# Rounding an angle in two VectorE passes instead of three, with the weights of the angle scaled by ScalarE

## What was changed

ACT multiplies the theta weights by 1/(2·pi) in place, before GpSimd splits them, so that the matmul's result is already in turns. DVE then adds the rounding constant in one pass and, in the second, takes it off and subtracts the angle, which leaves the fraction with its sign turned round. The scale of the sine changes sign; the cosine uses the absolute value.

```diff
@@ mixing_pool
             pool.wait_ge(ch_mm, CT * CHUNKS * LATE)
-            pool.wait_ge(theta_loaded, 16)
+            pool.wait_ge(theta_scaled, 1)
             split(wth[:, :, :], wtl[:, :, :], raw_theta, theta_split)
@@ rotation_scalar
-                nc.scalar.activation(trig[:, s, 1, :], frac[:, s, 0, :], ACT.Sin, scale=TWO_PI)
+                nc.scalar.activation(trig[:, s, 1, :], frac[:, s, 0, :], ACT.Sin, scale=-TWO_PI)
@@ rotation_vector
-                nc.vector.tensor_scalar(a, bank, 1.0 / TWO_PI, ROUND, ALU.mult, ALU.add).then_inc(round_step, 1)
-                dve.wait_ge(round_step, 2 * m + 1)
-                nc.vector.tensor_scalar(a, a, ROUND, None, ALU.subtract).then_inc(round_step, 1)
-                dve.wait_ge(round_step, 2 * m + 2)
-                nc.vector.scalar_tensor_tensor(f, bank, 1.0 / TWO_PI, a, ALU.mult,
-                                               ALU.subtract).then_inc(frac_ready, 1)
+                nc.vector.tensor_scalar(a, bank, ROUND, None, ALU.add).then_inc(round_step, 1)
+                dve.wait_ge(round_step, m + 1)
+                nc.vector.scalar_tensor_tensor(f, a, ROUND, bank, ALU.subtract, ALU.subtract).then_inc(frac_ready, 1)
@@ last_quarter_scalar
+            act.wait_ge(theta_loaded, 16)
+            nc.scalar.activation(raw_theta, raw_theta, ACT.Copy, scale=1.0 / TWO_PI).then_inc(theta_scaled, 1)
             act.wait_ge(cols_ready, 2)
```

More of the change, by code:

```diff
@@ L1277, in program @@
             "p (s r n) -> p s r n", s=2, r=2)
-        theta_loaded, ch_loaded = sem("theta_loaded"), sem("ch_loaded")
+        theta_loaded, theta_scaled, ch_loaded = sem("theta_loaded"), sem("theta_scaled"), sem("ch_loaded")
         tok_loaded = [sem(f"tok_loaded{s}") for s in range(2)]
```

## The program it belongs to

```python
theta = x @ w_theta                       # x: (2, 768, 512), w_theta: (512, 512)
cos_t, sin_t = (np.cos(theta), np.sin(theta))
zr, zi = x * cos_t, x * sin_t
y = np.einsum('ts,bsd->btd', w_tok_r, zr) + np.einsum('ts,bsd->btd', w_tok_i, zi)
u = x + y
return u + np.maximum(u @ w_ch, 0.0)
```

## The kernel as it stood

| | |
|---|---|
| median of 3 runs | 533.1 us (533.01 to 533.81) |
| profiled execution | 532.71 us, span 530.9 us, granted clock 1.00 |
| PE busy | 522.8 us (98%) |
| DVE, ACT, POOL busy | 261.7, 167.2, 185.0 us |
| rounding passes, 12 each: L1422, L1424, L1426 | mean 691, 802, 691 ns |
| L1424, shortest, median, longest | 427, 741, 1511 ns |
| split of the theta weights on GpSimd (L1339, L1342) | 1.92 us at 287.6, 4.61 us at 289.7 |
| ACT idle before its first tile of the last quarter (at 289.76) | 9.87 us |

### Profiler output for the unedited kernel

The page is one execution under the profiler, slowest core; times in us unless marked ns, Lnnn a source line. Parts: engine busy times, 40 slices in busy tenths (PEclk is TensorE's granted clock), DMA queues, the critical chain, the costliest instruction groups (busy, mean ns, idle before and its releaser), DMA issues.

```text
span 530.9 us, 8616 instructions
## 1 busy us (share of the span) xinstructions
PE 522.8 (98%) x3342; PEld 478.1 (90%) x3342; DVE 261.7 (49%) x666; ACT 167.2 (31%) x430; POOL 185.0 (35%) x165
## 2 busy tenths in 40 slices
PE   8999999999999999999999999999999999999997
PEld 7799799888998999989998899897899999999997
DVE  7855647556575362221322213456776578115054
ACT  6654344433543421111110011465645431000010
POOL 6693200000000001992003300132799797462600
DMA  7672134230220000252000200000032223433102
GB/s 236 234 259 85 42 123 145 84 90 1 89 67 21 1 0 1 79 159 81 0 1 0 90 0 1 0 2 0 1 89 60 59 70 96 133 90 115 34 31 89
DMA packets 24809, 36.65 MB, mean 69 GB/s; under 512 B 2240, under 2 KB 17600, under 8 KB 24768
## 3 DMA queue, kind: packets, MB, share of 16 engines
q1 hardware_dynamic: 24768, 36.09, 21.5%
HBM read 32.94 MB, written 3.15 MB: 68 GB/s over the span
## 4 chain that ended last, share of the span: by engine, by line
PE 84%; POOL 9%; DVE 3%; issue 2%; ACT 1%; DMA 0%; DVEq 0%; POOLq 0%; ACTq 0%
PE bank L1598 13%; PE bank L1214 13%; PE bank L1000 12%; PE bank L981 12%; PE bank L1232 11%; PE bank L1616 6%; POOL trig L1359 4%; PE bank L604 4%; PE bank L563 3%; PE bank L584 3%; POOL ring_l L1342 3%; PE bank L1450 3%; POOL ring_h L1339 2%; PE bank L890 1%; PE bank L530 1%
## 5 line engine op out<-in xcount | busy, mean ns | idle before, releaser
L981 PE MATMUL bank<-xnT,w1h 128*128 128x256 f32 x368 | 69.9, 290 | 0.0
L1214 PE MATMUL bank<-xnT,w1h 128*128 128x384 f32 x256 | 65.2, 335 | 0.0
L1598 PE MATMUL bank<-ring_h,z_hi 128*128 128x384 f32 x192 | 64.9, 338 | 0.1
L1598 PE MATMUL bank<-ring_h,z_lo 128*128 128x384 f32 x192 | 64.3, 335 | 0.0
L1598 PE MATMUL bank<-ring_l,z_hi 128*128 128x384 f32 x192 | 64.2, 334 | 0.0
L981 PEld LDWEIGHTS bank<-xnT,w1h 128*128 128x128 f32 x368 | 57.2, 191 | 2.3 <-issue 1.7
L1359 POOL TENSOR_TENSOR trig<-x,trig 128x512 f32<-128x512 f32 x24 | 32.8, 1387 | 67.6 <-ACT trig L1406 67.6
L882 POOL TENSOR_TENSOR rstd<-rtmp,minus_half 128x2 f32<-128x2 f32 x6 | 4.2, 697 | 137.7 <-DVE rtmp L853 137.7
L981 PE MATMUL bank<-xnT,w1l 128*128 128x256 f32 x184 | 51.9, 282 | 0.0
L1342 POOL TENSOR_TENSOR ring_l<-raw,ring_h 128x768 fp32r<-128x768 f32 x24 | 47.9, 1996 | 2.0
L512 ACT ACTIVATE sp_buf<-sp_buf,row_max 128x232 f32<-128x232 f32 (+1 forms) x96 | 44.3, 465 | 9.7 <-DVE row_max L456 9.7
(11 more groups left out here) (133 smaller groups left out, 1108.3 us busy)
## 6 DMA issues: line engine op xcount, KB each, us to landing
raw<-wtokT SPq DMA_DIRECT2D x24, 384.0 KB, 3.3
raw<-w SPq DMA_DIRECT2D x8, 1024.0 KB, 5.9
v_sb<-vwin SPq DMA_DIRECT2D x16, 256.0 KB, 2.8
q_sb<-qT SPq DMA_DIRECT2D x24, 128.0 KB, 3.6
outT<-out_sb SPq DMA_DIRECT2D x16, 192.0 KB, 1.9
k_sb<-kcols SPq DMA_DIRECT2D x16, 184.0 KB, 3.6
v_sb<-vwin SPq DMA_DIRECT2D x8, 192.0 KB, 4.1
k_sb<-kcols SPq DMA_DIRECT2D x8, 132.0 KB, 4.1
```

Source lines behind the costliest of these rows:

```text
L981: last = nc.tensor.matmul(bank_of(n)[:, 0:AN], wt[q][:, d, f * P:(f + 1) * P], xnT[:, AT * c:AT * c + AT, low, d, :], start=d == 0 and m = ...
L1214: last = nc.tensor.matmul(h_bank[f % 2][:, 0:CN], wt[slot][:, d, fs], tokens(low, d), start=first, stop=(d == DC - 1 and wt is w1l))
L1598: last = nc.tensor.matmul(bank, zt[b][:, s, r, ds], wt[j % RING][:, r, :], start=(s == 0 and r == 0 and m == 0), stop=(s == TILES - 1 and ...
```

## Expected

From 280 us on TensorE sets the time; two long waits (about 0.75 us each), a short one (0.25 us) and most of 0.5 us at the token split give 2.2 us off 533.1: 530.9 us, 8 in 10 between 530.2 and 532.2.

## Measured

New time over old: 0.9948, so faster.

The changed kernel took 530.71 us (median of 6 runs, 530.36 to 531.19), the kernel before 533.57 us in the same comparison (6 runs, 533.01 to 535.29). The ratio is 0.9948, with a 95% interval of 0.9936 to 0.9960. A second comparison, made later, gave 531.01 against 533.29 us, ratio 0.9951 (0.9938 to 0.9964). The profiled execution of after took 530.76 us, its span is 529.0 us and the granted clock 1.00.

The account below looks back on a forecast made before the run.

Parts of the forecast that it names:

- The main step: Tile at 372.8 us: taking out DVE's middle rounding pass lets TensorE's theta matmuls start 0.77 us earlier.
- TensorE is held by DVE's order of work: Before theta matmuls: DVE does three rounding passes, then the next transposed tile's low part, and only that releases TensorE.
- The terms of those waits: Waits before theta matmuls: two long ones give back about 0.75 us each, a short one 0.25 us.
- the short wait: One 0.5 us wait before a theta matmul, forecast to give back 0.25 us, the middle pass being quicker there.
- the two long waits: Two waits before theta matmuls, 1.7 us together, forecast to give back about 0.75 us each.
- GpSimd's token split: Two TensorE waits, 0.6 us, for GpSimd's split of token weights; earlier rotation was to remove most of 0.5 us.
- The other nine tiles give nothing: In nine tiles TensorE doesn't wait for the middle pass, so dropping it there was to gain nothing.
- The scaling is free: ACT's added 128x2048 pass over the theta weights should cost nothing, as GpSimd waits 46 us for TensorE before splitting them.
- The way to 535 us: Weights landing or scaled late hold the first theta matmul and ACT's next hidden tiles about 2 us; slower had chance 0.03.
- the sum of 2.2 us: Total forecast gain off 533.1 us, from the two long waits, the short wait and the token split.

## Review

### Why the prediction was right

The main cause: TensorE was the limit and lost time only where it waited for DVE and GpSimd, and the dropped pass stood in front of those waits. The stretch from the third quarter's first matmul to the last matmul fell from 306.33 to 304.07 us, 2.26 us, against a forecast of 2.2 us. With the two passes and unscaled weights it fell to 304.01 us; with the scaling and three passes it stayed at 306.43 us. The main step holds, and one side step failed: that nine of the twelve tiles give nothing.

- **TensorE is held by DVE's order of work.** The prediction said that the next theta matmul waits for the low part that stands behind the rounding passes. Two passes in only the three tiles with such a wait removed all of it: the last tile's theta matmuls began 188.91 us after the third quarter's start, against 190.65 before and 188.97 in the changed kernel. Computing that low part earlier, with all three passes kept, gained 1.07 us, so it's the time to the low part that counts, and not DVE's load. It gained less than the 2.26 us because ACT's high part then came last at one tile (0.68 us), and another 0.51 us went behind it, where TensorE waited again for GpSimd's split and before a transpose.
- **The terms of those waits.** It forecast 0.25, 0.75 and 0.75 us, 1.75 in sum. The theta matmuls of the last tile moved by 1.68 us. Right behind the waits the matmuls came 0.46, 0.73 and 0.70 us earlier, and 0.21 us of that was lost again further on. So the short wait was put too low, at half of what it gave: the middle pass took 0.43 us there and all of it came back. The middle pass took 0.70 and 0.74 us at the two long waits, and it was right to take it as it stood there.
- **GpSimd's token split.** It forecast that most of 0.5 us would go; 0.57 us went. That this comes from a shorter DVE chain was right, but looser than it sounded. Added to the three tiles above, two passes in tile 10 alone left a wait of 0.65 us, since a second chain through tile 11 was nearly as long; in tiles 10 and 11 both they left none. Without the three tiles, tiles 10 and 11 gained 0.14 us only. There a low part of DVE's began 0.14 us after an instruction of GpSimd's instead of together with it, and took 2.79 us instead of 1.22 us; that this is what cost the rest is read from the traces and wasn't tested. No term of the prediction has such a thing.
- **"The other nine tiles give nothing"** is the step that failed, although it cost the sum nothing. Two passes in those nine alone gained 0.84 us: 0.57 us at the token split, which the prediction had put under GpSimd and not under these tiles, and 0.27 us at tile 4's wait, because GpSimd's multiply then ended ahead of tile 4's middle pass, which fell from 0.70 to 0.43 us.
- **The scaling is free.** ACT did it in 1.91 us at 280.1 us, within 10 us in which it had nothing to do, and GpSimd went on waiting 46.0 us for TensorE. The way to 535 us did not open.
- **The time.** 530.9 us was forecast and 530.71 us measured, 531.01 us in a second comparison. That the sum of 2.2 us lies within 0.1 us of 2.26 us is in part luck: the long waits were put 0.07 us too high, the short one 0.2 us too low, the 0.21 us lost on the way are in no term, and the split gave 0.1 us more than its term. The medians fell by 2.86 us in the first comparison and by 2.28 us in the second; the traces place 2.26 us, and nothing places the 0.6 us more of the first.

### What to carry to other kernels

Where TensorE is the limit, list its waits with their tile, and count a saved pass of another engine first in the tiles whose chain ends at such a wait: here five of twelve tiles carried all of 2.26 us. Take the pass at the duration it has in that tile, since beside GpSimd it took 0.51 to 1.51 us instead of 0.43 us. Such a sum leaves out how two engines shift against one another: a pass saved in one tile gave 0.27 us at a wait of another, and a low part that began 0.14 us too late took 1.6 us longer. A constant factor moved into weights that are prepared once is free if the engine that applies it is idle then, and once the limiting engine has no wait left, further reordering around it brings nothing.

### What the runs showed of the hardware

**DVE's pass in SBUF and GpSimd.** The middle pass, which read and wrote SBUF, took between 427 and 1511 ns for the same shape. The longest, in DVE's timeline of before, began 0.06 us after GpSimd's multiplies, in GpSimd's:

```profile
342.68 1.51 DVE L1424 TENSOR_SCALAR frac<-frac 128x512 f32<-128x512 f32 x1
```

```profile
342.62 2.73 POOL L1359 TENSOR_TENSOR trig<-x,trig 128x512 f32<-128x512 f32 x2 [41.87 <-ACT trig L1406]
```

The pass was held and not slowed all along. Each of the nine passes of before that began while an instruction of GpSimd was running ended 0.28 or 0.29 us after that instruction, however long that took, and the three others took 0.43 us. In tile 4 of the kernel before the pass ended at 367.57 us and GpSimd's multiplies at 367.28 us. In the kernel with two passes in tiles 0, 4 and 5, a middle pass began at 396.48 us, 0.06 us before one instruction of GpSimd ended and 0.03 us before the next began; it took 0.43 us, with GpSimd busy throughout. The low part of a rotated tile, with two operands in SBUF, took 1.21 us alone and up to 2.79 us beside GpSimd; wherever it took more than 1.22 us, it ended 1.07 to 1.09 us after the instruction of GpSimd that it had found running. So it matters how much of GpSimd's instruction is left when the pass begins. It works the other way too: where such a low part began within 0.01 us of an instruction of GpSimd's, it took 1.22 us, and GpSimd's took 2.93 us instead of 1.85 us.

The passes that read PSUM took 0.68 to 0.69 us in either kernel and whatever GpSimd did; the new second pass reads both and stayed within 686 to 691 ns in all twelve tiles. So the change took away a pass that was the shortest alone and the longest in company. The Trainium skill, GPSIMD Engine Reference, section Specifications, says that GpSimd shares its SBUF interfaces with VectorE, with contention for VectorE's instructions in a two-port mode or with two SBUF inputs; the trace agrees, with 0.43 against 1.51 us for the middle pass. The Trainium skill, VectorE: DVE Perf Modes, section Why PSUM operands drop a tier, says that an operand in PSUM rules out the mode that uses both SBUF ports for one tensor; the trace agrees, with 0.69 us beside 0.43 us.

**The clock behind waits.** With four passes in every tile, weight loads stood idle 2.05 us before tile 5's theta matmuls and 2.30 us before tile 6's; the granted clock was 0.88 from 378 to 380 us, 0.50 from 380 to 382 us and 1.00 again from 384 us. With the fourth pass in tile 5 alone, the waits were 0.95 and 2.28 us, and the clock stayed at 1.00 in the profiled execution.
